# Exponentials and scores by halves, the hash as four products in another block, and outputs turned one block later

## The edit

- The exponential of a block is made as two ScalarE instructions of 384 columns, each with its own row sum and semaphore (`probs_left`, `probs_ready`). TensorE issues the scores of the left half (high and low part) after the first, those of the right half after the second.
- The hash of heads 2 and later is made from another input, in which q and k of the head are stacked on the 128 partitions (`hash`, loaded by `load_pair`), with a 128x32 weight that holds proj for both: four products of 192 columns rather than eight of 64 rows. It runs in block 0, behind the first value products, into another PSUM bank; VectorE takes it in block 1 (192 columns rather than 384), GpSimd scales it, and the bits are placed by eight smaller transfers.
- The turning of the output moves from block 3 to block 4, and so does the scaling of it on VectorE; every head's block 5 ends with a wait for that scaling.

The core of the diff:

```diff
...
         ring = [ps[:, 4 + b, 0:HC] for b in range(2)]
         o_ps = ps[:, 6, 0:HC]
         hash_ps = ps[:, 6:8, 0:HC // 2]
+        QT = S // NQ
+        pair_ps = ps[:, 7, 0:QT]
 
 
         ones_set = sem("ones_set")
...
                 sp.dma_start(nat_v[:, r, :, :].rearrange("p t d -> p (t d)"),
                              v_dram[bass.ds(n, 1), :, :].rearrange("a p n -> p (a n)")).then_inc(v_in[r], DMA)
 
-            def place_bits(n, r):
+            def load_pair(n):
+
+                sp.dma_start(pair_qk, hash_dram[bass.ds(n, 1), :, :].rearrange("a p s -> p (a s)")).then_inc(pair_in, DMA)
+
+            def place_first_bits():
+
+                sp.wait_ge(bits_scaled, 1)
+                for j in range(NQ):
+                    sp.dma_start((stack_a2, stack_b2)[j % 2][1][D:D + QUAD, (j // 2) * HC:(j // 2 + 1) * HC].bitcast(F32),
+                                 bits[j * QUAD:(j + 1) * QUAD, :].bitcast(F32)).then_inc(bits_in[1], DMA)
+
+            def place_bits(n, r, m):
 
                 sp.wait_ge(bits_scaled, n)
+                sp.wait_ge(scores_ready, m * TILES + TILES)
                 for j in range(NQ):
-                    sp.dma_start((stack_a2, stack_b2)[j % 2][r][D:D + QUAD, (j // 2) * HC:(j // 2 + 1) * HC].bitcast(F32),
-                                 bits[j * QUAD:(j + 1) * QUAD, :].bitcast(F32)).then_inc(bits_in[r], DMA)
+                    for w, stack in enumerate((stack_a2, stack_b2)):
+                        at = j * QUAD + w * (QUAD // 2)
+                        sp.dma_start(stack[r][D:D + QUAD // 2, j * QT:(j + 1) * QT].bitcast(F32),
+                                     bits[at:at + QUAD // 2, 0:QT].bitcast(F32)).then_inc(bits_in[r], DMA)
 
             w1_halves = w1.rearrange("e (h c p) n -> p (e h) c n", p=P, h=2)
             w2_halves = w2.rearrange("e (h c p) n -> p (e h) c n", p=P, h=2)
...
             load_qk(2, 0, both)
 
             def body(m, r, k):
-                if within(m, 1):
-                    place_bits(m + 1, 1 - r)
+                if isinstance(m, int) and m == 0:
+                    place_first_bits()
                 if within(m, 2) and (not isinstance(m, int) or m > 0):
-                    sp.wait_ge(hash_ready, m + 2)
                     sp.wait_ge(k_again, m + 2)
                     load_qk(m + 2, r, both)
+                if within(m, 3):
+                    sp.wait_ge(hash_ready, m + 3)
+                    load_pair(m + 3)
                 if within(m, 1):
                     if not isinstance(m, int) or m > 0:
                         sp.wait_ge(o_ready, m)
...
                 nc.gpsimd.tensor_tensor(stack_b1[r][upper, :], src[upper, 1, :], stack_b1[r][upper, :], ALU.subtract)\
                     .then_inc(k_low, 1)
 
-            def scale_bits(n):
+            def scale_bits(n, cols, times):
 
                 pool.wait_ge(hash_taken, n + 1)
-                nc.gpsimd.tensor_tensor(bits[:, :], bits[:, :], bit_times.broadcast_to([P, HC]), ALU.mult)\
+                nc.gpsimd.tensor_tensor(bits[:, 0:cols], bits[:, 0:cols], times.broadcast_to([P, cols]), ALU.mult)\
                     .then_inc(bits_scaled, 1)
 
             pool.wait_ge(consts_in, DMA)
...
             high_k(1, both_second)
             low_k(1, 1, both_second)
             pool.wait_ge(k_low, 2)
-            scale_bits(1)
+            scale_bits(1, HC, bit_times)
             pool.wait_ge(bits_scaled, 1)
             low_q(1, 1, both_second)
 
             def body(m, r, k):
+                if within(m, 2) and (not isinstance(m, int) or m > 0):
+                    pool.wait_ge(k_low, m + 2)
+                    pool.wait_ge(k_again, m + 2)
+                    scale_bits(m + 2, QT, pair_times)
                 if within(m, 2):
                     pool.wait_ge(qk_in[r], (k + 2) * 2 * DMA)
                     pool.wait_ge(scores_ready, m * TILES + TILES)
...
                         .then_inc(q_high, 1)
                     high_k(r, both)
                     low_q(m + 2, r, both)
-                    scale_bits(m + 2)
+                    if isinstance(m, int) and m == 0:
+                        scale_bits(m + 2, QT, pair_times)
+                    pool.wait_ge(q_low, m + 3)
                     pool.wait_ge(bits_scaled, m + 2)
                     low_k(m + 2, r, both)
                     nc.gpsimd.tensor_tensor(stack_b2[r][lower, :], both[lower, 1, :], over(k_scale, lower), ALU.mult)\
...
                                                 src[rows, j % 2, first:first + HC // 2], start=True, stop=True)
                 last.then_inc(hash_ready, 1)
 
-            def scores(m, r, p):
+            def pair_hashes():
+
+                for j in range(NQ):
+                    last = nc.tensor.matmul(pair_ps[j * QUAD:(j + 1) * QUAD, :], pair_w, pair_qk[:, j * QT:(j + 1) * QT],
+                                            start=True, stop=True)
+                last.then_inc(hash_ready, 1)
+
+            def scores(m, r, p, before=None):
 
                 rows = slice(p * P, (p + 1) * P)
-                for a, b, used in ((stack_a1, stack_b1, P), (stack_a2, stack_b2, D + QUAD)):
-                    for c in range(2):
-                        cols = slice(c * HC, (c + 1) * HC)
+                for c in range(2):
+                    cols = slice(c * HC, (c + 1) * HC)
+                    if before is not None:
+                        pe.wait_ge((probs_left, probs_ready)[c], before + 1)
+                    for a, b, used in ((stack_a1, stack_b1, P), (stack_a2, stack_b2, D + QUAD)):
                         last = nc.tensor.matmul(s_ps[p % 2][:, c, :], a[r][0:used, rows], b[r][0:used, cols],
                                                 start=(a is stack_a1), stop=(a is stack_a2))
                 last.then_inc(scores_ready, 1)
 
-            def transpose_probs(m, p, meanwhile=lambda: None):
+            def transpose_probs(m, p):
                 for b in range(2):
                     if not isinstance(m, int) or m * TILES + p > 0:
                         pe.wait_ge(t_taken[b], m * TILES + p)
                     for j in range(HALF):
                         kt = b * HALF + j
-                        if kt == TILES - 1:
-                            meanwhile()
                         last = nc.tensor.transpose(ring[b][:, j * P:(j + 1) * P], probs[:, p % 2, kt * P:(kt + 1) * P],
                                                    ident[:, :])
                     last.then_inc(t_ready[b], 1)
...
                         pe.wait_ge(q_low, m + 2)
                         pe.wait_ge(k_low, m + 2)
                         pe.wait_ge(k_again, m + 2)
-                        pe.wait_ge(bits_in[1 - r], (k + 1) * NQ * DMA)
+                        pe.wait_ge(bits_in[1 - r], placed(1 - r, k))
                     if isinstance(m, int) and m == 0 and p + 2 == HALF:
                         pe.wait_ge(q_low, 1)
                         pe.wait_ge(late_bits, 1)
-                    pe.wait_ge(probs_ready, m * TILES + p + 1)
                     if p + 2 < TILES or within(m, 1):
-                        scores(*target(m, r, k, p))
-                    hashing = p == TILES - 2 and within(m, 2)
-
-                    def hashes_can_run():
-                        if hashing:
-                            pe.wait_ge(qk_in[r], (k + 2) * 2 * DMA)
-                            pe.wait_ge(hash_taken, m + 2)
-                            if within(m, -1):
-                                pe.wait_ge(x_scaled, m)
-
-                    transpose_probs(m, p, hashes_can_run)
+                        scores(*target(m, r, k, p), m * TILES + p)
+                    else:
+                        pe.wait_ge(probs_ready, m * TILES + p + 1)
+                    transpose_probs(m, p)
                     if p == 0 and within(m, -1):
                         pe.wait_ge(v_in[1 - r], (k + r) * DMA)
                         pe.wait_ge(hash_taken, min(m + 2, HEADS) if isinstance(m, int) else m + 2)
                         times_v(m - 1, 1 - r, 0)
+                    if p == 0 and within(m, 2):
+                        pe.wait_ge(hash_taken, m + 2)
+                        pe.wait_ge(pair_in, (m + 1) * DMA)
+                        pair_hashes()
                     if p == 2 and within(m, -1):
                         times_v(m - 1, 1 - r, 1)
-                    if p == HALF and within(m, -1):
+                    if p == HALF + 1 and within(m, -1):
                         transpose_o(m - 1)
-                    if hashing:
-                        hashes(both)
-                    if p == TILES - 1 and within(m, -1) and not within(m, 2):
+                    if p == TILES - 1 and within(m, -1):
                         pe.wait_ge(x_scaled, m)
 
             heads(pe, body)
...
             def exps(m, r, p):
                 g = m * TILES + p
                 act.wait_ge(min_ready, g + 1)
```

(55 more changed lines are left out.)

## The program it belongs to

```python
def _attn_ref(q, k, v, proj):
    scale = 1.0 / np.sqrt(D)
    q_bits = (np.einsum('bhsd,dk->bhsk', q, proj) > 0).astype(np.int64)   # 6 bits
    k_bits = (np.einsum('bhsd,dk->bhsk', k, proj) > 0).astype(np.int64)
    powers = 2 ** np.arange(n_bits)
    q_bucket = np.sum(q_bits * powers, axis=-1)
    k_bucket = np.sum(k_bits * powers, axis=-1)
    mask = q_bucket[:, :, :, None] == k_bucket[:, :, None, :]
    scores = scale * np.matmul(q, k.transpose(0, 1, 3, 2))
    scores = np.where(mask, scores, -1000000000.0)
    scores = scores - np.max(scores, axis=-1, keepdims=True)
    attn = np.exp(scores)
    attn = attn / (np.sum(attn, axis=-1, keepdims=True) + 1e-09)
    return np.matmul(attn, v).astype(np.float32)

def reference(...):
    x = attention output, laid out as (1536, 512)
    x = _moe_ref(x, phi, w1, w2)          # 8 experts, 4 slots each
    return _moe2_ref(x, w_in, w_out)      # h * sigmoid(1.702 h) between two products
```

## Baseline

| | |
|---|---|
| time, median of 3 | 435.36 us |
| profiled execution, its own time | 435.5 us |
| span of the profile | 433.7 us |
| TensorE (PE) busy | 426.5 us, 98% |
| VectorE (DVE) busy | 277.2 us, 64% |
| ScalarE (ACT) busy | 239.0 us, 55% |
| GpSimd (POOL) busy | 132.0 us, 30% |
| granted TensorE clock | full (1.00) in the stretches read |
| chain that ended last | PE 95%, DVE 2%, ACT 2% |
| from 60 to 220 us, inside the heads | PE 159.7, ACT 123.0, DVE 114.2, POOL 96.2 of 160 us |

### Profiler output for the unedited kernel

One profiled execution on the slowest core, in us unless ns is written; L12 is line 12 of the kernel. 1 busy time (PEld: TensorE's weight loads), 2 busy tenths in 40 slices (PEclk: granted clock), 3 DMA queues, 4 the chain that ended last, 5 costly groups with the idle time before them and its releaser, 6 DMA issues.

```text
span 433.7 us, 8307 instructions
## 1 busy us (share of the span) xinstructions
PE 426.5 (98%) x2999; PEld 317.7 (73%) x2999; DVE 277.2 (64%) x615; ACT 239.0 (55%) x481; POOL 132.0 (30%) x102
## 2 busy tenths in 40 slices
PE   9999999999999999999999999999999999999996
PEld 7777687677777776776766655368888888888885
DVE  3867776777667676677753621078985855666661
ACT  5877877878778787778774331158642322132121
POOL 2858755686557755586100000000000000000000
PEclk9999999999999999999999999999999999999999
DMA  4564554445535465347427799991000200020002
GB/s 172 169 229 139 192 196 121 174 134 189 189 116 165 161 191 158 138 142 279 138 97 267 263 379 398 403 391 38 0 2 7 91 0 2 1 97 2 0 0 98
DMA packets 28185, 64.28 MB, mean 148 GB/s; under 512 B 3072, under 2 KB 7168, under 8 KB 28160
## 3 DMA queue, kind: packets, MB, share of 16 engines
q1 hardware_dynamic: 28016, 63.55, 42.8%
q10 hardware_dynamic: 144, 0.39, 0.3%
HBM read 57.84 MB, written 3.15 MB: 141 GB/s over the span
## 4 chain that ended last, share of the span: by engine, by line
PE 95%; DVE 2%; ACT 2%; issue 0%; POOL 0%; ACTq 0%; POOLq 0%
PE ps L623 17%; PE ps L645 15%; PE ps L635 13%; PE ps L924 10%; PE ps L926 10%; PE ps L925 10%; PE ps L813 3%; PE ps L834 3%; PE ps L901 3%; PE ps L613 2%; PE ps L605 2%; DVE low_raw L1100 1%; ACT arena L951 1%; PE ps L654 1%; PE ps L695 1%; PE ps L888 1%
## 5 line engine op out<-in xcount | busy, mean ns | idle before, releaser
L1100 DVE TENSOR_REDUCE low_raw<-ps 128x1 f32<-128x768 f32 x96 | 91.5, 953 | 58.7 <-PE ps L623 58.0
L951 ACT ACTIVATE arena<-ps,exp_bias,exp_scale 128x768 f32<-128x768 f32 x96 | 95.2, 992 | 12.9 <-DVE exp_scale L1103 9.5
L623 PE MATMUL ps<-stack_b,stack_a 128*128 128x384 f32 (+1 forms) x380 | 91.5, 362 | 1.3 <-ACT arena L951 1.2
L945 ACT COPY arena<-ps 128x384 f32<-128x384 f32 x144 | 63.7, 477 | 34.2 <-PE ps L635 34.2
L623 PEld LDWEIGHTS ps<-stack_b,stack_a 128*128 128x128 f32 (+1 forms) x380 | 61.8, 189 | 25.1 <-ACT arena L951 23.7
L635 PE MATMUL ps<-const,arena 128*128 128x128 f32 x576 | 78.9, 272 | 0.4 <-ACT arena L945 0.3
L924 PE MATMUL ps<-w_high,g_high 128*128 128x512 f32 x192 | 74.8, 390 | 0.0
L926 PE MATMUL ps<-w_high,g_low 128*128 128x512 f32 x192 | 74.7, 389 | 0.0
L925 PE MATMUL ps<-w_low,g_high 128*128 128x512 f32 x192 | 74.7, 389 | 0.0
L635 PEld LDWEIGHTS ps<-const,arena 128*128 128x128 f32 x576 | 68.7, 140 | 4.5 <-ACT arena L951 0.5
L1069 ACT ACTIVATE arena<-ps 128x512 f32<-128x512 f32 x48 | 28.5, 599 | 75.1 <-PE ps L901 75.1
(11 more groups left out here) (135 smaller groups left out, 406.2 us busy)
## 6 DMA issues: line engine op xcount, KB each, us to landing
ring_lo<-in_moe_w SPq DMA_DIRECT2D x6, 2048.0 KB, 12.1
ring_lo<-in_moe_w SPq DMA_DIRECT2D x12, 1024.0 KB, 5.2
arena<-in_qk SPq DMA_DIRECT2D x31, 384.0 KB, 3.5
arena<-in_moe_w SPq DMA_DIRECT2D x3, 2048.0 KB, 8.4
arena<-in_v SPq DMA_DIRECT2D x16, 192.0 KB, 2.4
ring_lo<-in_moe_w_in SPq DMA_DIRECT2D x2, 1536.0 KB, 15.5
out<-ring_lo SPq DMA_DIRECT2D x12, 256.0 KB, 2.1
x_sb<-in_moe_w SPq DMA_DIRECT2D x2, 1024.0 KB, 6.7
```

Of the source, the lines that this page charges most:

```text
L623: last = nc.tensor.matmul(s_ps[p % 2][:, c, :], a[r][0:used, rows], b[r][0:used, cols], start=(a is stack_a1), stop=(a is stack_a2))
L945: nc.scalar.copy(probs_t[:, place(r, p), b * HALF:(b + 1) * HALF, :], ring[b].rearrange("p (a s) -> p a s", a=HALF)).then_inc(t_taken[b], 1)
L951: nc.scalar.activation(probs[:, p % 2, :].rearrange("p (c s) -> p c s", c=2), s_ps[p % 2], ACT.Exp, bias=exp_bias[:, r, p:p + 1], scale=ex ...
L1100: nc.vector.tensor_reduce(low, s_ps[p % 2], axis=AX.XY, op=ALU.min).then_inc(min_found, 1)
```

## Forecast, written ahead of the run

TensorE was taken to bound the heads, ScalarE next: 0.1 to 0.2 us gained, 0.35 to 0.5 us lost to the hash, net about +0.25 us in 14 heads, +3.5 us, giving 438.5 us, range 433.5 to 442 us.

## On the chip

New time over old: 1.0159, so slower.

The kernel after takes 442.11 us (median of four runs, 441.69 to 442.42) against 435.44 us of the kernel before, measured beside it: 1.0159 times as long, 95% interval 1.0147 to 1.0171. It is 6.7 us slower.

A forecast was written before the change was run, and what follows sets the result against it.

The forecast's parts named there:

- What limits TensorE's row: In the attention heads TensorE sets the end, about 13.8 us a head; ScalarE is next, and the hash filled its shadow.
- The price of the hash in its new place: In block 0, behind the value products, nothing hides the hash: it costs 0.35 to 0.5 us a head.
- what blocks 3 to 0 give back: With the hash out of block 4, this stretch gains at most 0.1 to 0.2 us a head; ScalarE's queue does not shrink.
- the pair of half exponentials: On ScalarE, two halves take 1.14 to 1.20 us, 0.15 to 0.2 us more than a whole exponential.
- The sum: Net about +0.25 us a head in 14 heads, +3.5 us, less a little in the last two heads: 438.5 us.
- The strongest way to the other side: Early left scores nearly remove the ScalarE wait, hash costs 0.3 us, each head gains 0.2 us: 432.5 us; faster given 0.27.

## Looking back

### Why the prediction was wrong

A head is worked in six blocks, 0 to 5. A block starts when TensorE issues a group of four score products, which may not start before ScalarE has made an earlier exponential. The hash is a short group of products for a later head.

**Main cause.** The hash left a place where it cost nothing for a place where it costs all of its 0.46 us. Before, blocks 3 to 5 took 5.13 us with the hash in block 4, and block 0 took 3.65 us, 8.78 us in all. After, blocks 3 to 5 take 4.82 us without it and block 0, less the hash, 3.96 us: again 8.78 us, to which the hash now adds 0.46 us. Three runs show it. Giving TensorE four idle products of the same size in block 4 of the kernel after left the time at 442.0 us. Taking the real ones out of block 0 brought it to 436.5 us. With the real ones put back in block 4, the hash bits came late in most heads and the kernel took 452.6 us, but the two heads that did not wait for them took 13.82 and 13.81 us, where a head of the kernel after takes 14.29 us and one of the kernel before 13.80 us.

**What limits TensorE's row.** The forecast said that TensorE sets the end, that ScalarE is next in line in blocks 3 to 0, and that the hash was filling time in block 4 in which TensorE would have waited for ScalarE. That was right. In the kernel after the sign of it shows only inside the merged score groups, 1.27 us for 0.97; busy shares show 98% in both kernels.

**The price of the hash in its new place.** Forecast 0.35 to 0.5 us a head, measured 0.46 us. That its eight records on TensorE stream about as long as the old sixteen did was also right: the timelines list 0.56 us for the old group and 0.53 us for the new one. The Trainium skill's page "TensorEngine Tiling (Array Packing)", section "Key Properties", says that changing the tiling mode drains the engine. In the trace of before the weight loads of the old hash, behind 128-column turns, begin after 0.17 us of idle time, which agrees with it, though the weight loads of the value products have 0.18 us of idle time among themselves with no change of mode. In block 0 the hash stands between 64-column and 128-column work. Without it the value products there take 2.09 us to the next scores, where the pace of their own weight loads (two of the twelve records every 0.32 us) gives an estimate of 1.94 us; that would fit one such change remaining either way, but no run isolates it.

**The step that failed: what blocks 3 to 0 give back.** The forecast took the hash out of block 4 and let this stretch gain 0.1 to 0.2 us a head. It gained nothing, as the two sums of 8.78 us show. The term that was mis-sized is the pair of half exponentials. The forecast put a half at 0.57 to 0.60 us and the pair at 1.14 to 1.20 us, from a copy of 477 ns. A half with its accumulator holds ScalarE for 0.66 us and the pair for 1.31 us, where a whole exponential holds it for 0.98 us (each from its start to that of the next instruction). Two pairs are in the stretch, so ScalarE's work there grew by 0.66 us rather than by 0.3 to 0.4. From the first exponential to the end of the last copy 3.85 us pass (91.96 to 95.81), where before 3.63 us passed and the forecast had 3.67 us. With whole exponentials in the kernel after, the stretch less the hash took 8.47 us in every second head (the heads between have 0.27 us more), a head less the hash 0.19 us less than before on average, and the time was 438.6 us: with the halves gone, the stretch gains what the forecast gave it. Without the left halves' row sums, 0.09 us less for each pair, the time was 440.0 us.

The forecast gave no term to the turning of the output, which moved from block 3 to block 4. Block 3 falls from 1.70 to 1.39 us with it; what the move is worth by itself was not run, and stays open.

The profile of before held a sign that the forecast did not use. It read that block 4 of a head without a hash takes 1.79 us (2.03 us with one), but not that block 5 of that head takes 1.79 us for 1.40 us, again waiting for ScalarE. Both blocks together are 3.58 us without the hash and 3.43 us with it.

The Trainium skill's page "Perfetto Trace Analysis", section "DVE / Act Engine Instruction (TENSOR_ADD, Activation, etc)", says that on trn2 the operations of ScalarE on SBUF are slowed by a fixed cost per instruction, so that the ratio is worst for small ones. The exponentials here read PSUM and write SBUF; this trace agrees in that they pay a fixed cost, 0.33 us more for the same 768 columns in two instructions, of which 0.09 us goes with one row sum. No run tells where the rest comes from.

**The sum.** Forecast +0.25 us in 14 heads, 3.5 us and 438.5 us less something in the last two. Measured +0.48 us in each of twelve heads, 5.8 us, and 1.1 us in head 1. A single wait of 0.64 us there, for hash bits to land in their new eight transfers, was not foreseen; the profile of before had no such transfers to show it.

**The strongest way to the other side** asked that the early left scores remove the wait for ScalarE, for 432.5 us. They did start early, but the wait moved to between the halves and stayed 0.3 us, twice in every second head and once in the heads between.

**The halves by themselves** are nearly free: in the kernel before, with nothing else changed, they took 436.3 us for 435.2, and 0.02 us a head. Their cost of 3.5 us in the kernel after (442.1 against 438.6 us with whole exponentials) appears only once the hash has left block 4. The costs of the two parts, 1.0 us for the halves and 3.3 us for the rest, do not add to 6.7 us; both spend the same slack.

### What to carry to other kernels

Work that TensorE does while it would wait for another engine costs nothing, so moving it elsewhere saves nothing on the busiest engine. Before moving it, ask what TensorE would wait for without it, and follow that over the next blocks too: a wait that goes in one block can come back in the next. Read the starts and the inner stops of TensorE's groups, since its busy share did not fall here. Splitting an instruction to release a consumer earlier pays only where the producer's queue has room for the second fixed cost; count the queue up to the last piece the consumer needs, not the first. A cheap test of whether a place is free is to add idle work of the same size there and see that the time stays. And where a run is spoilt by something else, look for the parts of it that were not.

### What was not expected of the hardware

- Exponential and accumulator: 0.98 us of ScalarE for 768 columns, 1.31 us for two times 384; without the accumulator of the first, 1.22 us.
- In the kernel after, where a half exponential mostly shows 0.66 to 0.68 us, those of blocks 0 and 1 show 0.71 to 0.74 us, and a copy there 0.52 for 0.47 us. No run here isolates a cause.
- The return of the loop over two heads: in the kernel after with whole exponentials, block 5 lasts 1.66 us in the heads that end an iteration and 1.39 us in the others, and 1.38 us in the last iteration, which has no way back. In the kernel before, and in the one with idle products in block 4, no such 0.27 us shows. It looks as if the return is hidden only where TensorE has enough work issued ahead; that was not tried by itself.
- Transfers of hash bits leave the queue about 0.63 us apart at 12 KB as at 48 KB, so that eight of 12 KB take 5 us where four of 48 KB took 2.4 us. Where the hash was made in block 4, TensorE waited for them, and block 3 grew by about 1.0 us or more in most heads.
